# Splitting the first MLP weight in the MLP's own block instead of at the end of the expert stage

**Trace summary.** One profiled execution on the slowest core, in us unless ns is written; L12 is line 12 of the kernel. 1 busy time (PEld: TensorE's weight loads), 2 busy tenths in 40 slices (PEclk: granted clock), 3 DMA queues, 4 the chain that ended last, 5 costly groups with the idle time before them and its releaser, 6 DMA issues. The chain is left out here.

```text
span 1215.5 us, 19536 instructions
## 1 busy us (share of the span) xinstructions
PE 1149.0 (95%) x7232; PEld 956.4 (79%) x7232; DVE 661.1 (54%) x1497; ACT 542.1 (45%) x1131; POOL 507.2 (42%) x482
## 2 busy tenths in 40 slices
PE   6999999999999999978898989879999999999998
PEld 4777777777777777758777778569898989899896
DVE  4778888777788777746555656654120212112120
ACT  4666666566666666535565656634020201111010
POOL 5788899998888888742232323210000000000000
PEclk9999999999999999989999999999999999999999
DMA  7111122211111211030000001123000101010000
GB/s 200 53 53 50 53 60 60 59 56 54 50 51 58 60 59 40 21 135 4 1 2 18 23 18 49 40 91 113 27 26 1 53 1 52 0 52 0 26 1 26
DMA packets 47559, 54.56 MB, mean 45 GB/s; under 512 B 10992, under 2 KB 29424, under 8 KB 46960
## 3 DMA queue, kind: packets, MB, share of 16 engines
q1 hardware_dynamic: 47472, 53.42, 14.3%
HBM read 43.97 MB, written 9.44 MB: 44 GB/s over the span
## 5 line engine op out<-in xcount | busy, mean ns | idle before, releaser
L545 DVE TENSOR_REDUCE part_max<-psA 128x1 f32<-128x384 f32 x480 | 258.8, 557 | 76.4 <-PE psA L331 58.5
L496 ACT ACTIVATE pT<-psA 128x576 f32<-128x576 f32 x288 | 187.4, 652 | 167.8 <-PE psA L350 162.3
L249 POOL TENSOR_TENSOR pT<-pT 128x576 f32<-128x576 f32 x160 | 229.2, 1432 | 27.1 <-ACT pT L496 6.0
L331 PE MATMUL psA<-kT,qT 128*128 128x384 f32 x480 | 181.6, 392 | 12.5 <-DVE part_max L545 8.2
L364 PE MATMUL psA<-pT,v_raw 128*64 128x288 f32 x1152 | 153.8, 412 | 0.0
L1584 ACT ACTIVATE hid_hi<-psC 128x384 fp32r<-128x384 f32 x96 | 47.2, 492 | 197.4 <-PE psC L1509 197.3
L341 PE MATMUL psA<-qT,kT 128*128 128x288 f32 x576 | 133.0, 313 | 0.4 <-ACT pT L496 0.4
L1603 DVE SCALAR_TENSOR_TENSOR hid_lo<-psC,hid_hi 128x384 fp32r<-128x384 f32 x96 | 53.5, 558 | 136.6 <-ACT hid_hi L1584 136.6
L331 PEld LDWEIGHTS psA<-kT,qT 128*128 128x128 f32 x480 | 89.8, 192 | 46.7 <-DVE part_max L545 30.4
L350 PE MATMUL psA<-qTm,kT 128*128 128x288 f32 x576 | 123.4, 296 | 0.2 <-ACT qTm L482 0.2
L364 PEld LDWEIGHTS psA<-pT,v_raw 128*64 128x64 f32 x1152 | 77.0, 136 | 53.3 <-issue 6.7
(11 more groups left out here) (158 smaller groups left out, 1931.4 us busy)
## 6 DMA issues: line engine op xcount, KB each, us to landing
k_raw<-in_k SPq DMA_DIRECT2D x32, 288.0 KB, 3.0
v_raw<-in_v SPq DMA_DIRECT2D x32, 288.0 KB, 2.8
q_raw<-in_q SPq DMA_DIRECT2D x32, 256.0 KB, 3.3
w_raw<-in_moe_w_ch SPq DMA_DIRECT2D x1, 4096.0 KB, 13.7
u_rows<-x_all SPq DMA_DIRECT2D x16, 256.0 KB, 2.0
w_raw<-in_moe_w_ch SPq DMA_DIRECT2D x16, 256.0 KB, 2.7
u_first<-u_rows SPq DMA_DIRECT2D x3, 768.0 KB, 4.5
u_second<-u_rows SPq DMA_DIRECT2D x3, 768.0 KB, 4.7
```

Source lines behind the costliest of these rows:

```text
L249: nc.gpsimd.tensor_tensor(pT[:, KT, :], pT[:, KT, :], pT[:, j, :], ALU.add).then_inc(part_summed, 1)
L331: nc.tensor.matmul(maxes[n % 2][:, 0:PIECE], qT[h % 3][:, t * P:(t + 1) * P], kT[u][:, c * PIECE:(c + 1) * PIECE], start=True, stop=True). ...
L496: nc.scalar.activation(pT[:, j, :].rearrange("p (a c) -> p a c", a=2), scores[n % 2][:, :, 0:HALF], ACT.Exp, scale=0.5 * float(D) ** -0.5) ...
L545: nc.vector.tensor_reduce(part_max[u][:, t, c:c + 1], maxes[n % 2][:, 0:PIECE], AX.X, ALU.max).then_inc(max_freed[n % 2], 1)
```

**Timings so far.**

| | before |
|---|---|
| median of 3 executions | 1217.81 us (1217.24 to 1219.47) |
| the profiled execution's own time | 1217.24 us |
| span of its profile | 1215.5 us |
| PE busy | 1149.0 us (95%) |
| DVE busy | 661.1 us (54%) |
| ACT busy | 542.1 us (45%) |
| POOL busy | 507.2 us (42%) |
| chain that ended last | PE L1509 16%, PE L1525 16%, PE L1494 1% |

**Reference program.**

```
q, k, v:  (4 batches, 8 heads, 1152, 64); queries are pooled in pairs to 576
attention          -> x   (4, 576, 512)
experts (E=4, top 2 of the gate), causal attention of width 64 each, wo -> x   (4, 576, 512)
u = x + U @ (V @ x)       U (576, 32), V (32, 576)
out = u + relu(u @ w_ch1) @ w_ch2      w_ch1 (512, 2048), w_ch2 (2048, 512)
all in float32
```

**Change tried.** w1 is no longer split inside the expert stage. The raw copy of w1 stays in SBUF until the MLP, and the two halves of the split are allocated in the MLP. There ScalarE makes the four high parts after the high parts of the first three tiles of transposed u, GpSimd makes the low part of chunk 0 and VectorE those of chunks 1 to 3. TensorE's first four feature tiles are computed apart, by a new `first_features`: after all four high parts of w1 come all products with them, and after all four low parts the products with those. The number of matmuls and of splits is the same. The tensors of the expert stage that were held at the right end of SBUF are allocated on the left.

```diff
@@ experts
-    W1_BEHIND = {("pv", YC - 1, 1): (0, 1), ("wo", 1): (2,), ("wo", QT - 1): (3,)}
...
-        w1_raw = until_last("w1_raw", [P, KC, F], F32)
-        right.close()
-        w1_s = [w1_stays.enter_context(nc.sbuf_tensor(f"w1_{n}", [P, KC, F], F32R, side="right"))
-                for n in ("hi", "lo")]
...
-            sp.dma_start(w1_raw[:, :, :], w1.rearrange("(c p) n -> p c n", p=P)
-                         ).then_inc(w1_loaded, 16)
+            load_w1(sp)
...
-                elif use == END[-1] and b == batches - 1:
-                    pool.wait_ge(w1_hi, KC)
-                    split_lo(nc.gpsimd, w1_s[1][:, KC - 1, :], w1_raw[:, KC - 1, :],
-                             w1_s[0][:, KC - 1, :]).then_inc(w1_lo, 1)
...
-                if b == batches - 1 and use in W1_BEHIND:
-                    for c in W1_BEHIND[use]:
-                        if c == 0:
-                            act.wait_ge(w1_loaded, 16)
-                        split_hi(nc.scalar, w1_s[0][:, c, :], w1_raw[:, c, :]).then_inc(w1_hi, 1)
...
-                if b == batches - 1 and use == ("pv", YC - 1, 1):
-                    for c in range(KC - 1):
-                        dve.wait_ge(w1_hi, c + 1)
-                        split_lo(nc.vector, w1_s[1][:, c, :], w1_raw[:, c, :], w1_s[0][:, c, :]
-                                 ).then_inc(w1_lo, 1)
@@ mlp
+        w1_s = [sb(f"w1_{n}", [P, KC, F], F32R) for n in ("hi", "lo")]
...
+        w1_room.close()
...
+        ON_POOL = 0
+
+        @block.gpsimd
+        def _(pool):
+            pool.wait_ge(w1_hi, ON_POOL + 1)
+            split_lo(nc.gpsimd, w1_s[1][:, ON_POOL, :], w1_raw[:, ON_POOL, :],
+                     w1_s[0][:, ON_POOL, :]).then_inc(w1_lo, 1)
...
                 for f in range(FC):
+                    if type(c) is int and c == 0 and f < 4:
+                        continue
...
+            def first_features():
+
+                pe.wait_ge(turn_lo, CH)
+                pe.wait_ge(w1_hi, KC)
+                for f in range(4):
+                    up_part(f, [part for part in PARTS3 if part[0] == 0])
+                pe.wait_ge(w1_lo, KC)
+                for f in range(4):
+                    up_part(f, [part for part in PARTS3 if part[0] == 1]).then_inc(up_done, 1)
...
             for t in range(CH):
                 turn(0, 0, t)
+            first_features()
             chunk(0, 0, True, 16)
...
             for t in range(CH):
                 turn(0, t)
+            for c in range(KC):
+                split1(c)
             chunk(0, 0, True)
...
+            def split1(c):
+                if c == 0:
+                    act.wait_ge(w1_loaded, 16)
+                split_hi(nc.scalar, w1_s[0][:, c, :], w1_raw[:, c, :]).then_inc(w1_hi, 1)
...
+            def split1(c):
+                if c == ON_POOL:
+                    return
+                dve.wait_ge(w1_hi, c + 1)
+                split_lo(nc.vector, w1_s[1][:, c, :], w1_raw[:, c, :], w1_s[0][:, c, :]
+                         ).then_inc(w1_lo, 1)
```

More of the change, by code:

```diff
@@ L727, with experts @@
     SPLITS = 26
-def experts(nc, ready, x_all, x_ready, ident, u_rows, u_saved, batches, w1, w1_stays, load_u):
+def experts(nc, ready, x_all, x_ready, ident, u_rows, u_saved, batches, load_w1, load_u):
     E, DM, HD, H, D = ready.E, ready.DM, ready.HD, ready.H, ready.D
@@ L810, in experts @@
         after_m = sb("after_m", [P, E, E])
+        xT = [sb(f"xT_{n}", [P, KC, SQ], F32R) for n in ("hi", "lo")]
         vals = [sb(f"vals{n}", [P, QT, VG]) for n in range(2)]
+        qT = [sb(f"moe_qT{n}", [P, SQ], F32R) for n in range(2)]
+        kT = [sb(f"moe_kT{n}", [P, 2, SQ], F32R) for n in range(2)]
+        probs = [sb(f"moe_probs{n}", [P, WIDE]) for n in range(PROBS)]
+        pT = [sb(f"moe_pT{n}", [P, QT, SQ]) for n in range(2)]
         neg_max = sb("moe_neg_max", [P, E, QT])
@@ L872, in experts @@
         padded = sem("k_lo_padded")
-        w1_loaded = sem("w1_loaded")
-        w1_hi = sem("w1_hi_done")
-        w1_lo = sem("w1_lo_done")
         block = ctx.enter_context(nc.Block())
@@ L1387, in _, with mlp @@
             over_segments(maximum, do, late=True)
-    return w1_s
-def mlp(nc, u_rows, saves, u_saved, u_first, u_loaded, w1_s, w2, out, ident):
+def mlp(nc, u_rows, saves, u_saved, u_first, u_loaded, w1_raw, w1_room, w1_loaded, w2, out, ident):
     TOKENS, DM = u_rows.shape
@@ L1446, in mlp @@
         saved = [sem(f"saved{n}") for n in range(2)]
+        w1_hi = sem("w1_hi_done")
+        w1_lo = sem("w1_lo_done")
         w2_hi = sem("w2_hi_done")
@@ L1547, in _, with per_chunk @@
             chunk(CHUNKS - 1, 1, False, 0)
-        def per_chunk(eng, turn, hidden, rows, split2):
+        def per_chunk(eng, turn, hidden, rows, split1, split2):
             def chunk(c, n, more):
@@ L1590, in split2 @@
                 split_hi(nc.scalar, w2_s[0][:, f, :], w2_raw[f % 2][:, :]).then_inc(w2_hi, 1)
-            per_chunk(act, turn, hidden, lambda c, n, t: None, split2)
+            per_chunk(act, turn, hidden, lambda c, n, t: None, split1, split2)
         @block.vector
@@ L1615, in split2 @@
                          ).then_inc(w2_lo, 1)
-            per_chunk(dve, turn, hidden, rows, split2)
+            per_chunk(dve, turn, hidden, rows, split1, split2)
 def build(nc, q, k, v, w_gate, wq, wk, wv, wo, U, V, w1, w2, out):
@@ L1642, in _ @@
                 pool.wait_ge(made, 3)
+        w1_room = ExitStack()
+        ctx.enter_context(w1_room)
+        w1_loaded = ctx.enter_context(nc.semaphore("w1_loaded"))
         CHUNK = 3
@@ L1651, in load_u, with load_w1 @@
                 "(t p) n -> p t n", p=P)).then_inc(u_loaded, 16)
+        def load_w1(sp):
+            sp.dma_start(w1_raw[:, :, :], w1.rearrange("(c p) n -> p c n", p=P)
+                         ).then_inc(w1_loaded, 16)
         with ExitStack() as until_mlp:
@@ L1658, in build @@
             ready.raw_room.close()
-            w1_s = experts(nc, ready, x_all, x_ready, ident, u_rows, u_saved, B, w1, ctx, load_u)
-        mlp(nc, u_rows, 16 * B * QT, u_saved, u_first, u_loaded, w1_s, w2, out, ident)
+            w1_raw = w1_room.enter_context(
+                nc.sbuf_tensor("w1_raw", [P, w1.shape[0] // P, w1.shape[1]], F32, side="right"))
+            experts(nc, ready, x_all, x_ready, ident, u_rows, u_saved, B, load_w1, load_u)
+        mlp(nc, u_rows, 16 * B * QT, u_saved, u_first, u_loaded, w1_raw, w1_room, w1_loaded, w2,
+            out, ident)
 _INS = ["q", "k", "v", "moe_w_gate", "moe_wq", "moe_wk", "moe_wv", "moe_wo",
```

**After the run.** New time over old: 1.0064, so slower.

| | before | after |
|---|---|---|
| median | 1217.89 us (1217.24 to 1219.47, 4 executions) | 1225.83 us (1225.30 to 1226.03, 4 executions) |
| ratio | | 1.0064, 95% interval 1.0052 to 1.0077 |
| profiled execution's own time, span | 1217.24 us, 1215.5 us | 1227.07 us, 1225.3 us |
| start of the MLP's first transpose to start of its first product | 3.24 us | 9.68 us |
| the 192 products of chunk 0's first layer | 33.55 us | 35.88 us |

The change makes the kernel 7.9 us slower. The profiled execution was 1.2 us above its kernel's median, and the MLP began 0.9 us later in it than before although the end of the expert stage took as long; so stretches are compared, not positions. A product here is one TensorE matmul; `down` stands for the first products of the low-rank mix, which read the results of `wo`.

A forecast was written before the change was run, and what follows sets the result against it. TensorE was taken to bound everything in the MLP, so a delay of its first product moves the end one for one. 1217.8 + 6.6 (copies) + 1.7 (clock) = 1226.1 us, range 1223.3 to 1229.5.

The forecast's parts named there:

- Nothing comes back in the expert tail: End of the expert stage: the w1 splits lie in gaps of TensorE's chain, so removing them gives back 0.
- 6.6 us for the four copies: Start of the MLP: ScalarE's four w1 copies after u's high parts delay TensorE's first product from 807.71 to 814.3 us.
- 1.7 us for the clock: MLP's first products: after 8 us idle TensorE restarts at full clock, soon halves; clock 0.72 over 6 us, +1.7 us.
- The low parts add nothing: MLP's first products: w1's low parts end at most 2.3 us behind, hidden by 32 high-part products taking over 5 us.
- The packed start of w2's splits is absorbed: Start of the MLP: TensorE needs about 2 us per feature tile, the two splitting engines less, so no cost.
- The way to the other side: Expert tail: splits held it up, MLP begins some 6 us sooner, no clock dip; about 1218.5 us; within 0.2% 0.04.

**Why the prediction was right.**

Forecast were 1226.1 us with a range of 1223.3 to 1229.5; measured were 1225.83 us. The main cause of the 7.9 us is that TensorE's first product in the MLP waits for four copies of w1 (7.20 us) which ScalarE begins only after the high parts of u: the first product came 9.68 us after the first transpose in place of 3.24. With one copy in place of four, the memory layout and the order of products as in the changed kernel, the time was 0.6 us over the kernel before (ratio 1.0010, 0.9997 to 1.0024).

- **Nothing comes back in the expert tail: right.** The prediction held that the w1 splits lay in gaps of the tail and put their removal at 0. From the first `wo` product to the first `down` product TensorE took 8.10 us with them and 8.09 without, with a wait of 0.88 us before `down` both times, and from there to the MLP's first transpose 10.77 and 10.92. In a second trace of the changed kernel the last stretch was 9.90 us, but there the clock was full in the tail. A kernel with one chunk split, also without splits in the tail but with half clock there, has 10.97.
- **6.6 us for the four copies: right, 6.44 us** (9.68 - 3.24), and 6.34 in the second trace. The copies took 7.2 us together, not 7.6, and the high parts of u were 0.1 us slower.
- **1.7 us for the clock: right that it costs, wrong on how, and too small.** The prediction had TensorE restart at full clock after the wait and then fall to half, about 3.4 us of half clock, as after an earlier wait in the kernel before. Instead the clock was at half before TensorE restarted. It fell at 806.5 us, during the last transposes, and in a second trace 3.6 us into the wait; after the restart it stayed at half for 5.1 us, until 820.2 us (5.8 in the second trace). The 192 products took 2.33 us longer than in the first trace of the kernel before, 1.7 longer than in its second. The Trainium skill, TensorE: Matmul & The Clock Gate, section Terms, puts the penalty at the throttled time times the lost share of the clock; by that, the 5.1 us at half in which TensorE worked are an estimated 2.6 us, and the trace is close with its 2.33. With TensorE given transposes during the wait, the clock stayed full, the products took 33.73 us, and the kernel ran 2.2 us faster than the changed one on the same chip.
- **The sum came out closer than its terms, partly by luck.** It had 6.6 + 1.7 = 8.3 us; the trace has 6.4 and 2.3, together 8.8, and the medians differ by 7.9. From `down` to the end of the kernel, where the half-clock stretch of the tail is counted too, two traces of each kernel give 421.8 and 422.4 us before, and 430.8 and 430.0 after: 8.3 us on average. The rest is within the scatter of executions, 1217.75 to 1223.83 us for the kernel before on one chip. The mean clock of an execution was recorded for all of them (on that chip a median of 0.987 before and 0.982 after), but not where in the kernel it was low, so how much of the clock's cost falls on these products over many executions stays open.
- **The low parts add nothing: right, for a reason that was partly wrong.** VectorE's last was to end 2.3 us behind the last copy; it ended 5.7 us behind (820.66 against 814.91), since its first took 4.92 us beside GpSimd's. They were needed at 823.03, as late as that only because the products before them ran at half clock. With the clock kept full they cost 0.21 us.
- **The packed start of w2's splits is absorbed: right.** In the changed kernel TensorE ran the 192 products without a wait. The new order of the first products alone, on the kernel before, gave a ratio of 1.0006 (0.9995 to 1.0016).
- **The way to the other side did not come about:** the expert tail was not sooner by 6 us, and the clock dipped.

**What to carry to other kernels.**

In this kernel the preparatory work was free only because it filled gaps of a dependent chain. Before moving such work, list what the first instruction of the next stage waits for and on which engine the moved work stands in line: that line, counted from when the engine is free, is the cost. Products that run at half clock after the wait can come on top (1.7 to 2.6 us here); with other work given to TensorE during the wait the kernel ran 2.2 us faster. Where the work must stand there, letting the consumer take it chunk by chunk, with the low parts on one engine, left a loss of 3.2 us (ratio 1.0025) in place of 7.9 (1.0064).

**What the runs showed of the hardware.**

- **GpSimd's subtraction held VectorE's up.** A subtraction of two 128x2048 float32 tensors in SBUF took VectorE 2.28 us, but 4.92 us when it began during GpSimd's own such subtraction: 2.77 us until that ended, and then 2.15 us, about its full time. GpSimd's took 4.52 us either way. The Trainium skill, SBUF — State Buffer, section SBUF: two separate sides, says of a VectorE operation with two SBUF inputs and a GpSimd operation that reads SBUF that whichever starts first holds the pair of ports for the whole instruction; the trace agrees. Here the help of GpSimd cost VectorE 2.6 us to save it 2.3. In the kernel before, the same GpSimd subtraction ran beside VectorE operations that take one input from PSUM, and these kept their 0.69 us.
- **Half-clock stretches differ in number and place between executions, and each moves the time by 1 to 2.6 us.** Of eight traces around the end of the expert stage, both of the kernel before have one stretch, in the expert tail (at 0.50 from 800 to 802 us in the first). Three have one there and a second that begins during the MLP's transposes: the first of the changed kernel, and those of the kernels with one chunk split and with only the order of products changed. In the last of these TensorE waited only 1.4 us between the transposes and the products, yet the 192 products took 35.31 us, and the execution took 3.1 us over its kernel's median. Two have full clock in the tail and fall later: the second trace of the changed kernel, in the wait, and the one with products chunk by chunk. One has none: that with TensorE kept busy during the wait. The tail from `down` to the first transpose took 10.7 to 11.1 us with a half-clock stretch in it and 9.9 without, and the 192 products 35.1 to 36.2 us where a stretch fell on their start, against 33.6 to 34.2 where none did. A single profiled execution sizes such a term to a microsecond or two at best.
